# Later row stores, earlier norms, 16-bit logits and a shorter sort chain in an attention and mixture-of-experts kernel

## What was changed

- The row stores of attention, one of 128 rows after each item, become six stores of 512 rows, issued at the last six items; the end of attention waits for all six.
- The embeddings and tau are loaded at item 12 of attention, and their norm is computed by ScalarE and VectorE inside items 15 to 17. The squares of the rows (with their sums) are taken on ScalarE inside attention, one item late.
- In `route` the transposed tiles are kept as two f16 halves (ScalarE writes the high one, VectorE the low one), the embeddings as well (side by side in 16 of the 32 columns), and the logits are six f16 matmuls per group in place of three f32 ones. The two parts are added after they are turned back.
- The sort chain: one-hot written in the other order, the low gates made before the counts are read, the lane numbers in f16, the number of tails by shift and maximum in place of 43 comparisons per expert, with this after `source`. Three gathers are begun in `route`, not six.
- The weight pieces 7 and 8 of expert 0 (for the dense layer) are loaded and split during the last expert; pieces are numbered by `number`.

```diff
@@ -208,9 +218,11 @@
             def load_v(it):
                 sp.dma_start(v_in[:, it.b], v_tok_in[it.c, it.b]).then_inc(s_vin[it.b], 16)
 
-            def keep_rows(it):
-                sp.wait_ge(s_o, it.n + 1)
-                sp.dma_start(x_rows[P * it.n:P * it.n + P, :], xrows[:, it.n, :]).then_inc(s_kept, 16)
+            def keep_rows(c):
+
+                sp.wait_ge(s_o, B * c + B)
+                sp.dma_start(x_rows[B * P * c:B * P * c + B * P, :].rearrange("(b p) w -> p b w", p=P),
+                             xrows[:, B * c:B * c + B, :]).then_inc(s_kept, 16)
 
             for n in range(B):
                 load_norm_keys(Item(0, n))
-                if it.n >= 0:
-                    keep_rows(it)
+                if it.n == 12:
+                    sp.dma_start(emb[:], expert_emb).then_inc(s_emb, 16)
+                    sp.dma_start(tau_in[:], tau.to_broadcast([P, 1])).then_inc(s_emb, 16)
+                if it.n >= NT - NCH:
+                    keep_rows(it.n - (NT - NCH))
 
             each_item(-SQUARE, body)
             for j in range(NSLOT):
                 weights.load(sp, 0, j)
...
@@ -587,6 +602,24 @@
                 act.wait_ge(s_op, it.n + 1)
                 nc.scalar.copy(xrows[:, it.n, 0:DM], out_bank[:, 0:DM]).then_inc(s_o, 1)
 
+            def square_rows(it):
+                act.wait_ge(s_o, it.n + 1)
+                need(act, s_sq, it.n - 1)
+                nc.scalar.activation(squares[:, it.n % 2], xrows[:, it.n, 0:DM], ACT.Square,
+                                     accum_out=ss[:, it.n:it.n + 1]).then_inc(s_sq, 1)
+
+            def embedding(k):
+
+                if k == 0:
+                    act.wait_ge(s_emb, 32)
+                    nc.scalar.activation(emb_sq[:], emb[:], ACT.Square, accum_out=emb_n[:, 0:1]).then_inc(s_ea, 1)
+                elif k == 1:
+                    act.wait_ge(s_ed, 1)
+                    nc.scalar.activation(emb_n[:, 2:3], emb_n[:, 1:2], ACT.Sqrt).then_inc(s_ea, 1)
+                else:
+                    act.wait_ge(s_ed, 7)
+                    nc.scalar.activation(emb_u[:], emb[:], ACT.Copy, scale=emb_n[:, 7:8]).then_inc(s_ea, 1)
+
             def body(it):
                 n0, n1, n2, n3, n8 = it.after(0), it.after(1), it.after(2), it.after(3), it.after(8)
                 if n1.exists():
@@ -610,6 +643,10 @@
                     keep_x(n2, 1)
                 if ends_keys(n8):
                     root(n8.c)
+                if 15 <= it.n < 18:
+                    embedding(it.n - 15)
+                if n0.after(-1).exists():
+                    square_rows(n0.after(-1))
                 if n0.exists():
                     keep_rows(n0)
                 if n2.exists():
@@ -624,6 +661,7 @@
             root(0)
             act.wait_ge(s_zero, 1)
             each_item(-8, body)
+            square_rows(Item(0, NT - 1))
 
         @block.vector
         def _(dve):
...
@@ -705,10 +743,32 @@
                         st, st, hop_bank[ps, 0:DM].rearrange("p (f a d) -> p f a d", f=2, a=NP), ALU.add)
                 last.then_inc(s_st, 1)
 
+            def embedding_norm(k):
+
+                total, root, a, b = emb_n[:, 1:2], emb_n[:, 2:3], emb_n[:, 3:4], emb_n[:, 4:5]
+                if k == 0:
+                    dve.wait_ge(s_ea, 1)
+                    nc.vector.tensor_scalar(total, emb_n[:, 0:1], TINY, None, ALU.max).then_inc(s_ed, 1)
+                    return
+                dve.wait_ge(s_ea, 2)
+                nc.vector.reciprocal(a, root).then_inc(s_ed, 1)
+                nc.vector.tensor_scalar(tau_in[:], tau_in[:], SC * SC, None, ALU.mult).then_inc(s_ed, 1)
+                dve.wait_ge(s_ed, 3)
+                nc.vector.scalar_tensor_tensor(out=b, in0=total, scalar=0.5, in1=a, op0=ALU.mult, op1=ALU.mult).then_inc(s_ed, 1)
+                nc.vector.reciprocal(tau_r[:], tau_in[:])
+                dve.wait_ge(s_ed, 4)
+                nc.vector.scalar_tensor_tensor(out=a, in0=root, scalar=0.5, in1=b, op0=ALU.mult, op1=ALU.add).then_inc(s_ed, 1)
+                dve.wait_ge(s_ed, 5)
+                nc.vector.tensor_scalar(b, a, 1e-6, None, ALU.add).then_inc(s_ed, 1)
+                dve.wait_ge(s_ed, 6)
+                nc.vector.reciprocal(emb_n[:, 7:8], b).then_inc(s_ed, 1)
+
             def body(it):
                 n0, n1, n2, n3, n4, n7, n8 = it.after(0), it.after(1), it.after(2), it.after(3), it.after(4), it.after(7), it.after(8)
                 if n0.exists():
                     solution(n0)
+                if 16 <= it.n < 18:
+                    embedding_norm(it.n - 16)
                 if n1.exists():
                     off_diagonal(n1, 4)
                 if ends_keys(n7):
@@ -799,7 +859,7 @@
 
 
 RING = 8
-AHEAD = 6
+AHEAD = 3
 NPC = 9
 NSLOT = 3
 FD = FF2 // E_N
...
+        need(sp, self.ready, k - NSLOT + 1)
         src, dst = self.piece(e, j)
-        sp.dma_start(dst, src).then_inc(self.staged[j % NSLOT], 16)
+        sp.dma_start(dst, src).then_inc(self.staged[k % NSLOT], 16)
 
     def high(self, act, e, j):
 
-        act.wait_ge(self.staged[j % NSLOT], (e * (NPC // NSLOT) + j // NSLOT + 1) * 16)
+        k = self.number(e, j)
+        act.wait_ge(self.staged[k % NSLOT], (k // NSLOT + 1) * 16)
         src, dst = self.split(e, j)
         self.nc.scalar.activation(dst[0], src, ACT.Copy, scale=SC).then_inc(self.high_ready, 1)
 
     def low(self, dve, e, j):
 
-        dve.wait_ge(self.high_ready, e * NPC + j + 1)
+        dve.wait_ge(self.high_ready, self.number(e, j) + 1)
         src, dst = self.split(e, j)
         self.nc.vector.scalar_tensor_tensor(out=dst[1], in0=src, scalar=SC, in1=dst[0],
                                             op0=ALU.mult, op1=ALU.subtract).then_inc(self.ready, 1)
...
@@ -1015,23 +1068,20 @@
 
             def logits(gr):
 
-                pe.wait_ge(s_xt, GT * gr + GT)
+                pe.wait_ge(s_xt, GT * gr + GT + 1)
                 rows = slice(LW * (gr % 4), LW * (gr % 4) + LW)
                 for c in range(DC):
-                    last = nc.tensor.matmul(lt_bank[gr // 4][rows, :], en_t[:, c, :], x_t[:, gr % 2, c, :],
-                                            start=c == 0, stop=c == DC - 1)
+                    for a in range(2):
+                        last = nc.tensor.matmul(lt_bank[gr // 4][rows, :], en_t[:, c, :], x_t[:, gr % 2, a, c, :],
+                                                start=c == a == 0, stop=c == DC - 1 and a == 1)
                 last.then_inc(s_lp, 1)
 
-            for t in range(GT):
-                turn_tile(t)
-            pe.wait_ge(s_act, 3)
             for c in range(DC):
                 last = nc.tensor.transpose(m_bank[0][:, 8 * c:8 * c + 8], emb_u[:, P * c:P * c + P],
                                            ident[0:E_N, 0:E_N])
-            last.then_inc(s_et, 1)
-            for t in range(GT, 2 * GT):
+            last.then_inc(s_xt_ps, 1)
+            for t in range(2 * GT):
                 turn_tile(t)
-            pe.wait_ge(s_en, 1)
             for gr in range(GROUPS):
                 logits(gr)
                 if gr + 2 < GROUPS:
@@ -1066,26 +1116,28 @@
 
         @block.scalar
         def _(act):
-            act.wait_ge(s_in, 16)
-            nc.scalar.activation(emb_sq[:], emb[:], ACT.Square, accum_out=emb_n[:, 0:1]).then_inc(s_act, 1)
             act.wait_ge(s_c, 1)
-            nc.scalar.activation(emb_n[:, 2:3], emb_n[:, 1:2], ACT.Sqrt).then_inc(s_act, 1)
-            act.wait_ge(s_c, 6)
-            nc.scalar.activation(emb_u[:], emb[:], ACT.Copy, scale=emb_n[:, 7:8]).then_inc(s_act, 1)
+            nc.scalar.activation(nrm[:, 1], nrm[:, 0], ACT.Sqrt).then_inc(s_act, 1)
+
+            def high_tile(t):
+                gr, j = t // GT, t % GT
+                act.wait_ge(s_xt_ps, t + 2)
+                if gr >= 2 and j == 0:
+                    act.wait_ge(s_lp, gr - 1)
+                nc.scalar.activation(x_t[:, gr % 2, 0, :, P * j:P * j + P],
+                                     t_bank[t % 4][:, 0:DM].rearrange("p (c n) -> p c n", c=DC), ACT.Copy,
+                                     scale=SC).then_inc(s_xh, 1)
 
             for t in range(NT):
-                if t >= 4:
-                    act.wait_ge(s_act, t)
-                nc.scalar.activation(sq_junk[:, t % 4], xrows[:, t, 0:DM], ACT.Square, accum_out=ss[:, t:t + 1]).then_inc(s_act, 1)
-                if t in (5, 11, 17):
-                    weights.high(act, 0, t // 6)
-            act.wait_ge(s_c, 8)
-            nc.scalar.activation(nrm[:, 1], nrm[:, 0], ACT.Sqrt).then_inc(s_act, 1)
-            act.wait_ge(s_lp, 4)
-            nc.scalar.copy(l_t[:, 0], lt_bank[0][:, :]).then_inc(s_lt[0], 1)
-            for j in range(NSLOT, NPC):
-                weights.high(act, 0, j)
-            act.wait_ge(s_c, 18)
+                high_tile(t)
+                if t % GT == 3 and t // GT < 5:
+                    weights.high(act, 0, t // GT)
+                if t == 5 * GT:
```

(168 more changed lines are left out.)

48 lines of the change are left out of this document (18 added, 30 removed).

## The program it belongs to

```python
# attention (delta rule), per batch, head and token, state is 48 x 48
y[:, :, t] = einsum('bhd,bhde->bhe', q_t, state)
state = state + beta_t * k_t (v_t - state k_t)^T          # k_t normalized
# rows of x: 3072 tokens x 384
xn = x / (norm(x) + 1e-6); en = expert_emb / (norm(expert_emb) + 1e-6)
logits = xn @ en.T / tau                                  # 3072 x 8
expert_idx = argmax(logits); gate_w = softmax(logits)[expert_idx]
out[mask_e] = gate_w * (relu(x[mask_e] @ w1[e]) @ w2[e])  # 8 experts, 384 -> 1024 -> 384
# dense layer, 384 -> 2048 -> 384
h = out @ w_in; g = where(h > 0, h, exp(min(h, 0)) - 1); return g @ w_out
```

## The kernel as it stood

| what | before |
|---|---|
| median of three runs | 1005.49 us (1000.99 to 1008.1) |
| the profiled execution's own time | 1013.44 us |
| span of the profiled execution | 1011.7 us |
| granted TensorE clock, mean | 0.961 |
| TensorE busy | 901.2 us, 89% |
| VectorE busy | 570.4 us, 56% |
| ScalarE busy | 558.0 us, 55% |
| GpSimd busy | 240.9 us, 24% |
| attention / route / experts and dense begin at | 0 / 323.7 / 386.9 us |

### Profiler output for the unedited kernel

The page is one execution under the profiler, slowest core; times in us unless marked ns, Lnnn a source line. Parts: engine busy times, 40 slices in busy tenths (PEclk is TensorE's granted clock), DMA queues, the critical chain, the costliest instruction groups (busy, mean ns, idle before and its releaser), DMA issues. The chain is left out here.

```text
span 1011.7 us, 27536 instructions
## 1 busy us (share of the span) xinstructions
PE 901.2 (89%) x11569; PEld 614.3 (61%) x11569; DVE 570.4 (56%) x991; ACT 558.0 (55%) x1041; POOL 240.9 (24%) x298
## 2 busy tenths in 40 slices
PE   3788888889985925999999999999999999999997
PEld 3677777778875414767666676555555555555553
DVE  7676677677762775865565532544444444444443
ACT  3666667677771714766666643545454454544543
POOL 5475656566643026200000000001001010010101
PEclk9999999899995866999999999999999999999999
DMA  8143434343202117545444500000000000000000
GB/s 308 46 138 110 139 118 140 106 133 110 81 27 80 51 50 217 174 147 156 143 152 144 150 1 2 1 1 32 1 1 32 1 31 0 0 31 0 32 1 32
DMA packets 38302, 78.83 MB, mean 78 GB/s; under 512 B 4008, under 2 KB 26672, under 8 KB 38192
## 3 DMA queue, kind: packets, MB, share of 16 engines
q1 hardware_dynamic: 35120, 67.77, 21.9%
q0 software_dynamic: 3072, 9.45, 2.8%
HBM read 67.76 MB, written 9.45 MB: 76 GB/s over the span
## 5 line engine op out<-in xcount | busy, mean ns | idle before, releaser
L1586 PE MATMUL bankH<-rows_or_y,wd 128*128 128x512 f16 (+1 forms) x864 | 201.7, 379 | 1.6 <-PEq L1227 1.6
L1598 PE MATMUL bankO<-wd,gd_hi 128*128 128x384 f16 x768 | 187.4, 326 | 1.3 <-DVE gd_lo L1675 0.7
L1586 PEld LDWEIGHTS bankH<-rows_or_y,wd 128*128 128x128 f16 x864 | 84.5, 98 | 93.6 <-issue 1.7
L1598 PE MATMUL bankO<-wd,gd_lo 128*128 128x384 f16 x384 | 125.2, 326 | 0.0
L675 DVE CAST_PREDICATED merge<-pair_mask,bankA 128x512 f16<-128x512 uint16 x120 | 85.2, 710 | 55.5 <-PE bankA L397 55.1
L1598 PEld LDWEIGHTS bankO<-wd,gd_hi 128*128 128x128 f16 x768 | 74.6, 98 | 62.7 <-DVE gd_lo L1675 3.5
L1702 POOL DMA_INDIRECT out<-o_rows,dest x24 | 25.6, 1068 | 343.3 <-ACT o_rows L1652 337.8
L1668 DVE SCALAR_TENSOR_TENSOR gd<-hd_exp,hd 128x512 f32<-128x512 f32 x96 | 66.4, 692 | 66.8 <-ACT hd_exp L1638 66.8
L1675 DVE SCALAR_TENSOR_TENSOR gd_lo<-gd,gd_hi 128x512 f16<-128x512 f32 x96 | 66.4, 692 | 64.5 <-ACT gd_hi L1646 64.5
L1349 PE MATMUL bankM<-xs_t,we 128*128 (+1 forms) x576 | 96.0, 316 | 3.7 <-issue 2.0
L1646 ACT ACTIVATE gd_hi<-gd 128x512 f16<-128x512 f32 x96 | 60.5, 630 | 69.0 <-DVE gd L1668 68.9
(11 more groups left out here) (218 smaller groups left out, 1598.9 us busy)
## 6 DMA issues: line engine op xcount, KB each, us to landing
kq_t<-in_kq_rows SPq DMA_DIRECT2D x24, 512.0 KB, 4.9
stage<-in_moe_w SPq DMA_DIRECT2D x24, 512.0 KB, 3.7
stage<-in_moe_w SPq DMA_DIRECT2D x32, 384.0 KB, 3.6
k_tok<-in_k_pad SPq DMA_DIRECT2D x24, 384.0 KB, 3.5
x_rows<-rows_or_y SPq DMA_DIRECT2D x24, 192.5 KB, 3.2
k_norm<-in_k_tok SPq DMA_DIRECT2D x24, 192.0 KB, 3.0
v_in<-in_v_tok SPq DMA_DIRECT2D x24, 192.0 KB, 3.3
stage<-in_moe_w_in SPq DMA_DIRECT2D x8, 384.0 KB, 3.5
```

What stands on the lines that cost most here:

```text
L1586: last = nc.tensor.matmul(h_bank[f % 4][:, :], wd1[:, a, c, P * f:P * f + P], y_t[:, b, c, bass.ds(blk * NB, NB)], start=c == a == b == 0, ...
L1598: last = nc.tensor.matmul(o_bank[s][:, 0:DM], (g_lo if a else g_hi)[:, f % 4, P * s:P * s + P], wd2[:, b, f, :], start=f == a == b == 0, s ...
```

## A guess before measuring

No engine was taken as full; what counts is how long each phase holds the next back. Terms +3 +1 -12 -3 -4.5 +2 +1 = -12.5 us gave 993 us, range 983 to 1001.

## Measured

The kernel now needs 0.68% less time.

The changed kernel took 999.04 us (median of 20 runs, 995.72 to 1002.82), the kernel before 1006.13 us beside it (20 runs, 1000.26 to 1010.43). The ratio is 0.9932, with a 95% interval of 0.9915 to 0.9949: 7.1 us faster, within 1%. The profiled execution of the changed kernel took 996.99 us; that of the kernel before took 1013.44 us and was slower than all 20 timed ones, so the difference of the spans (16.4 us) overstates the gain by more than double, and the phases have to be read one by one.

A forecast was written before the change was run, and what follows sets the result against it.

The forecast's parts named there:

- fewer gathers: Routing's end, before the experts: three gathers instead of six, limited by VectorE's tail, were to save 4.5 us.
- late tiles: Expert 0: gathers moved into it may be late for its sorted tiles, giving 2 us back.
- the sort chain: Routing: cheaper one-hot and lane comparisons, and gates split earlier so GpSimd's products no longer precede the gathers, 3 us less.
- The tile loop: Routing to the last logits copy: 16-bit halves, embedding and squares ready, VectorE setting the pace; 36.9 us becomes 25, 12 less.
- The row stores: End of attention: the last store carries four tiles instead of one, so routing starts about 3 us later.
- The work moved into attention: Attention: squares in the scalar queue may delay some evictions, 1 us over 24 items; at worst 0.7 us per item (17 us).
- The late weight pieces: Two weight pieces, loaded and split late, were to cost 1 us.

## Looking back

### Why the prediction was right in direction and range and too large in its gain

I had forecast 993 us (983 to 1001) and a gain over 1% as the likeliest case. It came out at 999.0 us, ratio 0.9932 (0.9915 to 0.9949): inside the range, faster, but by 0.7%. The main cause of the gain is routing: the loop that transposes the tiles and makes the logits fell from 36.9 to 23.1 us. The main reason why so little of it is left is the first expert, which now takes 7.1 us longer to its last sorting transposes (31.8 to 38.9 us), 5.4 of them before its first matmul. Of the forecast gain of 12.5 us, 5.4 did not come: fewer gathers and late tiles came out 6.2 us worse than forecast and the sort chain 3.9 us worse, while all other terms together came out about 4.7 us better. That the time lies inside the range owes something to these errors of opposite sign.

- **The tile loop, forecast -12 us, measured -13.8.** Right in size, and the copies on VectorE do set the pace with some waits for ScalarE. But I gave the 16-bit logits too much weight: with f32 logits put back and everything else of the change left in, the loop took 27.1 us, 4.0 us more, and the kernel 3.7 us more by its ratio to the kernel before (0.9969 against 0.9932, intervals overlapping). Only 4.0 us are due to 16 bits. The other 9.8 come, as far as the timelines tell, from work that was taken out: the embedding norm and the squares (first logits 4.4 us earlier, groups no longer held up) and two weight pieces that VectorE split before it copied the last logits (2.3 us).
- **Fewer gathers before the experts, forecast -4.5 us and +2 for late tiles; measured -3.4 and +7.1.** This is the step that failed most: expected was a net gain of 2.5 us, and it cost 3.7. I had priced the gathers moved into expert 0 at 2 us, as a slower supply of its sorted tiles, and did not look at the order of the two queues that use them. VectorE and ScalarE each work through their queue in order, and the gating of tiles 3 and 5 (the multiplication of their rows by the gates), whose rows could be used only 6.2 and 4.8 us after their gathers began, stood before the halves of tile 2 (its transpose, written as a high and a low f16 part), for which TensorE waited until 9.6 us after the experts began. With six gathers begun before the experts again it was 4.15 us; with the two operations exchanged and still three gathers it was 3.9 us. Expert 0 got 6.5 and 3.7 us shorter by these two edits, and the whole kernel, outside attention, 3.1 and 4.0 us.
- **The sort chain, forecast -3 us, measured +0.9.** The one-hot took 0.50 us instead of 1.03, but the operation behind it began only 0.22 us sooner; a copy of the second part of the logits (0.45 us), the low gates and a conversion of the lane numbers (0.2 us each) now stand in front of the place comparison, which came 9.2 us after the last logits copy instead of 8.45. And making the gates early did not clear the way: GpSimd then multiplied while VectorE compared lanes, and these four comparisons took 6.43 us instead of 4.52. With the gates made late again they took 4.52 us. What the early gates did bring, a first gather 0.5 us after the row numbers instead of 2.2, went into that. The Trainium skill ("GPSIMD Engine Reference", section 1, Specifications) says that GpSimd shares its SBUF interfaces with VectorE, with contention for VectorE operations with two SBUF inputs; the comparisons have two, and this trace agrees. That lane numbers in 16 bits make them no faster is also seen: the comparison of 576 elements took 0.76 us with f32 and with f16 operands. The Trainium skill ("VectorE: DVE Perf Modes", What auto-detection actually checks) asks for 16-bit tensors with step 1 for the doubled rate. One of the two inputs here is broadcast along its innermost dimension, which is step 0, so the trace does not contradict it.
- **The row stores, forecast +3 us, in fact a gain.** The longer last store is there (+2.2 us; I had forecast it by its size). What I missed is that stores after each item cost attention more. The kernel before with nothing changed but the stores took 1001.98 us against 1006.45 (ratio 0.9946, 0.9928 to 0.9964), a gain of 5.4 us, and TensorE's idle time without a visible releaser, between 36 and 300 us, fell from 13.7 to 7.5 us. When the changed kernel was given its store after each item back, that idle time rose from 9.5 to 13.4 us in the profiles, but the timed runs showed no loss (0.9931, 0.9904 to 0.9957, against 0.9932), so how much of the 5.4 us the change as a whole keeps is open, and so is why the stores make TensorE idle.
- **The work moved into attention, forecast +1 us for the squares.** The squares fit: away from transfers an item takes 10.72 us with them and without. The embedding norm does not. The item in which VectorE makes its reciprocals took 13.5 to 14.6 us in the profiles of the changed kernel and of the five variants of it, and 10.7 or 11.1 us in the kernel before and in that with only its stores moved: 2.4 to 3.9 us, for which I had no term at all. No run moved the norm alone; this is read from the profiles. The timeline of the changed kernel, VectorE:

```profile
237.45 0.77 DVE L757 SCALAR_TENSOR_TENSOR emb_n<-emb_n 8x1 f32<-8x1 f32 x1
238.14 0.14 DVE L758 RECIPROCAL tau_r<-tau_in 128x1 f32<-128x1 f32 x1
238.25 1.07 DVE L760 SCALAR_TENSOR_TENSOR emb_n<-emb_n 8x1 f32<-8x1 f32 x1
...
239.53 0.15 DVE L764 RECIPROCAL emb_n<-emb_n 8x1 f32<-8x1 f32 x1
239.61 0.66 DVE L713 CAST_PREDICATED merge<-pair_mask,bankA 128x512 f16<-128x512 uint16 x1
```

and GpSimd in the same stretch, with TensorE's wait behind it:

```profile
237.38 0.83 POOL L353 TENSOR_TENSOR u<-w,rate 128x384 f32<-128x384 f32 x1 [2.11 <-DVE w L733]
238.16 2.38 POOL L340 TENSOR_TENSOR bt_lo<-bt_pt,bt_hi 64x512 f16<-64x512 f32 x2
```

```profile
240.33 0.44 PE L412 MATMUL bankA<-x_inv,bt_hi 128*128 128x64 f16 x8 [2.46 <-DVE merge L713]
```

Two operations on 8 x 1 elements took 0.77 and 1.07 us here, beside GpSimd, and 0.15 us each in routing before, where GpSimd was idle. Each ended when a GpSimd product did: at 238.22 us, the first product at 238.21, and at 239.32, half of the next two at 239.35. The reciprocal between them, with one input, took 0.14 us. This fits a wait for the rest of the running GpSimd operation, whatever the size of one's own. All of this stands in front of a merge for which TensorE waits in every item, 0.6 us on average before the change; this time it waits 2.46 us, and the granted clock from 240 to 244 us is 0.57, so that the item loses more than the wait.

- **The late weight pieces, forecast +1 us, measured +0.5.** What follows the last sorting transposes took 593.4 us instead of 592.9.

By the profiles' phases outside attention the sum is -6.6 us, against the timed -7.1. If both are right, the gain of the moved stores and the price of the embedding norm and the squares about cancel inside attention; the interval of the timed gain (5.1 to 8.6 us) leaves room for 1.5 to 2 us either way. The profiles agree in direction: the kernel before with the stores moved alone left attention at 307.1 us, the changed kernel and its variants with six stores, which have squares and embedding norm there too, at 310.1 to 312.6.

### What to carry to other kernels

When a transfer is begun later, follow every in-order queue that waits for it down to the first result that somebody else needs: what stands behind the wait is stalled, whether it needs the data or not, and exchanging two operations can be worth as much as the earlier transfer. Work is not free off the critical path merely because it is small: a handful of tiny operations in front of the one for which TensorE waits cost one item 2.4 to 3.9 us by the profiles. And a change with many parts wants each part run alone, since here a supposed cost (the stores) was a gain and the named feature (16-bit logits) was worth 4 us of 14.

### What was not expected of the hardware

- TensorE idled for 1 to 2 us at a time with no wait that the profile can name, and more of it where row stores ran through the whole of attention (13.4 and 13.7 us against 6.9 to 10.2). With the DMA share at 1.06 and 356 GB/s it worked for 1.27 us of 4. That transfers cause this is suggested by these numbers; how, no run shows. After two such gaps the granted clock of the next 4 us was 0.61 and 0.64, that is partly at 1.2 instead of 2.4 GHz, although TensorE was busy all the time there.
- A VectorE operation with two SBUF inputs beside GpSimd took several times its own duration when it was tiny (0.77 and 1.07 us instead of 0.15), ending with the GpSimd operation, and about twice when it was long (the last three comparisons of 768 elements came 1.82 us apart instead of 0.87). GpSimd pays too: its two products for the gates took 3.68 us beside the comparisons and 2.26 us behind them in the kernel before.
- A gather of 128 rows took 3.4 us to land as a median of 24, and 6.2 us at worst, in the changed kernel.
